# A three-stage sequence-mixing kernel: third result buffer in the middle stage, its loads issued by ScalarE, and the first MLP tile started before the stage's last group

### Which function is being tuned?

```python
B, S, D = 4, 4224, 192
# block 1: a 7-tap causal filter with softmax weights per token and head -> x
def _moe_ref(x, w_ch1, w_ch2):
    X = np.fft.fft(x, axis=1)
    X = np.fft.fft(X, axis=2)
    mixed = np.real(X).astype(np.float32)
    u = x + mixed
    mu = np.mean(u, axis=-1, keepdims=True)
    var = np.mean((u - mu) ** 2, axis=-1, keepdims=True)
    un = (u - mu) / np.sqrt(var + 1e-06)
    ch = np.maximum(un @ w_ch1, 0.0) @ w_ch2          # 192 -> 768 -> 192
    return (u + ch).astype(np.float32)
# block 3: theta = x @ w_theta; zr = x cos(theta), zi = x sin(theta);
#   u = x + w_tok_r @ zr + w_tok_i @ zi (4224 x 4224 each); out = u + relu(u @ w_ch)
```

### What was edited?

- A third result buffer `mst2`, on the memory of the tile buffers UR4 to UR7, with its own semaphore. Stage C's step 1, the first to load one of those, waits for all stores of stage B.
- The loads `traw` of groups 4 to 15 are issued by ScalarE instead of SyncE: one of a group's three transfers behind the last copy of the group four before it, the other two behind the first two copies of the following group.
- The x1 rows of tiles 0 to 3 are loaded at groups 0 to 2. The steps -3, -2 and -1 of SyncE move from group 10, group 12 and behind the stage to groups 6, 9 and 11.
- Mean and variance of tiles 0 and 1 follow groups 9 and 13 on VectorE; ScalarE normalizes tile 0 after group 11, and tile 1 after group 15.
- Tile 0 is transposed before the last group. That group takes its four parts in the order 1, 2, 3, 0, and `uh` and `ul` of tile 0 are made while its products run; then `mlp_up` of tile 0 follows, with waits for fewer of the last products.
- 30 products of 128 x 128 (`idn` with itself) into bank 7, which nothing reads, stand between the last product of stage A and the first of stage B.

The diff:

```diff
--- before.py
+++ after.py
@@ -212,7 +212,12 @@
         angle = alloc(C, "angle", [P, BD])
         zsc = alloc(C, "zsc", [P, 2, BD])
 
-        UR = [alloc(C, f"UR{k}", [P, B, D]) for k in range(8)]
+
+        UR = [alloc(C, f"UR{k}", [P, B, D]) for k in range(4)]
+        V = ExitStack()
+        mst2 = alloc(V, "mst2", [P, 4, B, D])
+        V.close()
+        UR += [alloc(C, f"UR{k}", [P, B, D]) for k in range(4, 8)]
         wth = alloc(C, "wth", [P, D], F32R)
         wtl = alloc(C, "wtl", [P, D], F32R)
         wts = alloc(C, "wts", [P, D], F32R)
@@ -232,7 +237,7 @@
         wt_raw = alloc(R, "wt_raw", [P, 2, D])
         R.close()
 
-        mst += [alloc(C, "mst1", [P, 4, B, D])]
+        mst += [alloc(C, "mst1", [P, 4, B, D]), mst2]
         w1t = alloc(C, "w1t", [P, F], F32R)
         wtt = alloc(C, "wtt", [P, D], F32R)
         C.close()
@@ -240,7 +245,8 @@
         b_zero, f_in = sem("b_zero"), sem("f_in")
         b_in = [sem(f"b_in{s}") for s in range(4)]
         g_ready, g_evac, m_ready = sem("g_ready"), sem("g_evac"), sem("m_ready")
-        m_out = [sem(f"m_out{s}") for s in range(2)]
+        m_out = [sem(f"m_out{s}") for s in range(3)]
+        x1_in = sem("x1_in")
         cw_in, cwh_ready, cwl_ready = sem("cw_in"), sem("cwh_ready"), sem("cwl_ready")
 
 
@@ -313,6 +319,17 @@
 
             return 64 * groups + (0 if k else 16)
 
+        def in_order(g):
+
+            return (1, 2, 3, 0) if g == NGB - 1 else (0, 1, 2, 3)
+
+        def part_t(g, part):
+
+            rows = traw[g % 4]
+            if part == 2:
+                return (rows[2:4].rearrange("p i b d -> p i (b d)"), t_scr[:, NT - 1, 4 * g:4 * g + 4, :])
+            return (rows[part:P:4].rearrange("p i b d -> p i (b d)"), t_scr[part, 0:NT - 1, 4 * g:4 * g + 4, :])
+
         up_bank = (2, 3, 4, 5, 2, 3)
 
 
@@ -465,18 +482,10 @@
             sp.dma_start(fs[:], f_seq).then_inc(s_const, 16)
             sp.dma_start(fc[:].rearrange("p b d -> p (b d)"), f_chan).then_inc(s_const, 16)
             sp.dma_start(fr[:], f_rest).then_inc(s_const, 16)
-            def load_t(g):
-                s = g % 4
-                for w in range(2):
-                    sp.dma_start(traw[s][w:P:4].rearrange("p i b d -> p i (b d)"),
-                                 t_scr[w, 0:NT - 1, 4 * g:4 * g + 4, :]).then_inc(b_in[s], 16)
-                sp.dma_start(traw[s][2:4].rearrange("p i b d -> p i (b d)"),
-                             t_scr[:, NT - 1, 4 * g:4 * g + 4, :]).then_inc(b_in[s], 16)
-
             def store_b(g):
-                rows = mst[g % 2][:].rearrange("p i b d -> p i (b d)")
+                rows = mst[g % 3][:].rearrange("p i b d -> p i (b d)")
                 tiles = m_scr[2 * g:2 * g + 2].rearrange("t (i w a) x -> w a (t i) x", i=2, w=2)
-                out_b = m_out[g % 2]
+                out_b = m_out[g % 3]
                 sp.wait_ge(m_ready, 4 * g + 4)
                 for w in range(2):
                     sp.dma_start(tiles[w], rows[w:P:4]).then_inc(out_b, 16)
@@ -527,7 +536,9 @@
                              t_scr[:, NT - 1, 4 * g:4 * g + 4, :]).then_inc(b_in[g], 16)
             for g in range(2, 4):
                 sp.wait_ge(b_zero, g + 1)
-                load_t(g)
+                for part in range(3):
+                    into, rows = part_t(g, part)
+                    sp.dma_start(into, rows).then_inc(b_in[g], 16)
 
             def load_pair(k, G):
                 sp.dma_start(wraw[k][:].rearrange("p a q m -> p (a q m)"),
@@ -554,6 +565,10 @@
             def load_u(n, s):
                 wait(sp, u_ready, n)
                 sp.dma_start(mbuf[:], m_scr[ds(n, 1)].rearrange("o p x -> p (o x)")).then_inc(m_in, 16)
+                if isinstance(n, int) and n < 4:
+
+                    sp.sem_inc(m_in, 64)
+                    return
                 wait(sp, y_out, 16 * (n - 5))
                 if isinstance(n, int) and n == NT - 1:
                     sp.dma_start(flat(tile(s)), x1_scr[S - P:S]).then_inc(m_in, 16)
@@ -573,7 +588,16 @@
                 sp.wait_ge(z_ready, n - 2)
                 sp.dma_start(z_scr[ds(2 * (n - 3), 2)].rearrange("q p x -> p q x"), zsc[:]).then_inc(z_out, 16)
 
+            def load_x1(n):
+                for part, c in quarters(n):
+                    sp.dma_start(flat(tile(n))[part], x1_rows[c:c + 1, 0:32, :].rearrange("o a x -> a (o x)")
+                                 ).then_inc(x1_in, 16)
+
             def step_c(n, s):
+                if isinstance(n, int) and n == 1:
+
+                    for k in range(3):
+                        sp.wait_ge(m_out[k], stored(k, (NGB + 2 - k) // 3))
                 if live(n + 3):
                     load_u(n + 3, s + 3)
                 if live(n - 2):
@@ -602,18 +626,20 @@
                 sp.wait_ge(x1_out[h], 16 * NG)
             for g in range(NGB):
 
-                if g == 10:
+                if g == 0:
+                    load_x1(0)
+                    load_x1(1)
+                if g == 1 or g == 2:
+                    load_x1(g + 1)
+                if g == 6:
                     for k in range(2):
                         sp.wait_ge(m_out[k], stored(k, 1))
                     step_c(-3, -3)
-                if g == 12:
+                if g == 9:
                     step_c(-2, -2)
+                if g == 11:
+                    step_c(-1, -1)
                 store_b(g)
-                if g + 4 < NGB:
-                    load_t(g + 4)
-            for k in range(2):
-                sp.wait_ge(m_out[k], stored(k, NGB // 2))
-            step_c(-1, -1)
             run_c(step_c, sp, 0)
             sp.wait_ge(y_ready, 2 * NT)
             for k in range(1, 3):
@@ -833,21 +859,13 @@
                         dve.wait_ge(x1_out[h], 16 * NG)
                 dve.memset(traw[s][:], 0.0).then_inc(b_zero, 1)
 
-            def group_b(j, s):
-                for i in range(4):
-                    q = 16 * j + 4 * s + i
-                    dve.wait_ge(g_evac, q + 1)
-                    even = mst[s % 2][:, i, :, 1:L]
+            def group_b(g):
+                for k, i in enumerate(in_order(g)):
+                    dve.wait_ge(g_evac, 4 * g + k + 1)
+                    even = mst[g % 3][:, i, :, 1:L]
                     hpart = bank[2 * i + 1][:, 0:4 * L].rearrange("p (b l) -> p b l", b=B)[:, :, 1:L]
-                    dve.tensor_tensor(mst[s % 2][:, i, :, D - 1:L:-1], even, hpart, ALU.subtract)
+                    dve.tensor_tensor(mst[g % 3][:, i, :, D - 1:L:-1], even, hpart, ALU.subtract)
                     dve.tensor_tensor(even, even, hpart, ALU.add).then_inc(m_ready, 1)
-
-            def step_b(j):
-                for s in range(4):
-                    group_b(j, s)
-
-            with dve.Fori(0, 3) as j:
-                step_b(j)
 
 
             def add_x2(m, s, i):
@@ -897,6 +915,31 @@
                 dve.tensor_tensor(z_at(zl, par, o, jj), z_of(o), f32(z_at(zh, par, o, jj)),
                                   ALU.subtract).then_inc(zlo_ready, 1)
 
+            def spread(n, s, k):
+                if k == 0:
+                    dve.wait_ge(u_ready, n + 1)
+                for b in (k, k + 1):
+                    dve.bn_stats(stats[:, b, :], tile(s)[:, b, :])
+
+            def variance(n):
+                dve.drain()
+                for b in range(B):
+                    dve.bn_aggr(mv[:, b, :], stats[:, b, :])
+                dve.drain()
+                wait(dve, un_ready, n)
+                dve.tensor_scalar(ve[:], mv[:, :, 1], 1e-6, None, ALU.add)
+                dve.tensor_scalar(shift_u[:], mv[:, :, 0], -1.0, None, ALU.mult)
+
+            def seed():
+                dve.drain()
+                dve.tensor_scalar(rstd[:].bitcast(I32), ve[:].bitcast(I32), -0.5, RSQRT_SEED,
+                                  ALU.mult, ALU.add).then_inc(seed_ready, 1)
+
+            def low_u(n):
+                dve.wait_ge(uh_ready, n + 1)
+                dve.tensor_tensor(ul1[:], bank[0][:], f32(uh1[:]), ALU.subtract)
+                dve.tensor_tensor(ul2[:], bank[1][:], f32(uh2[:]), ALU.subtract).then_inc(ul_ready, 1)
+
             def step_c(n, s):
                 if live(n - 1):
                     add_x2(n - 1, s - 1, 1).then_inc(x2_ready, 1)
@@ -904,31 +947,18 @@
                     if live(n):
                         hidden_low(n, k)
                     if live(n + 2) and k in (0, 2):
-                        if k == 0:
-                            dve.wait_ge(u_ready, n + 3)
-                        for b in (k, k + 1):
-                            dve.bn_stats(stats[:, b, :], tile(s + 2)[:, b, :])
+                        spread(n + 2, s + 2, k)
                     if live(n - 1) and k in (1, 2):
                         low_y(n, k - 1)
                     if z_part(n, k):
                         t, number = z_part(n, k)
                         low_z(t, 0, t, number)
                     if live(n + 2) and k == 3:
-                        dve.drain()
```

(143 more changed lines are left out.)

### Where does the old version spend its time?

One profiled execution on the slowest core, in us unless ns is written; L12 is line 12 of the kernel. 1 busy time (PEld: TensorE's weight loads), 2 busy tenths in 40 slices (PEclk: granted clock), 3 DMA queues, 4 the chain that ended last, 5 costly groups with the idle time before them and its releaser, 6 DMA issues.

```text
span 3137.0 us, 56961 instructions
## 1 busy us (share of the span) xinstructions
PE 3036.3 (97%) x17530; PEld 2871.1 (92%) x17530; DVE 2445.6 (78%) x4263; ACT 1322.6 (42%) x2474; POOL 1639.4 (52%) x1537
## 2 busy tenths in 40 slices
PE   6888889999999999999999999999999999999999
PEld 4666569989989899999999999999999999999999
DVE  8888667767788887878878787877878787877776
ACT  2223346666666443334334343433433343333443
POOL 7898026666776554535445454545445454553221
PEclk9999999999999999999999999999999999999999
DMA  7776742322333665656666666666656566565442
GB/s 244 273 278 213 257 142 102 127 101 102 120 127 112 226 233 209 238 215 225 232 221 228 219 232 215 232 225 219 238 202 238 209 239 223 216 233 175 129 151 66
DMA packets 213485, 618.44 MB, mean 197 GB/s; under 512 B 20324, under 2 KB 61540, under 8 KB 211236
## 3 DMA queue, kind: packets, MB, share of 16 engines
q1 hardware_dynamic: 203892, 603.58, 54.8%
q10 hardware_dynamic: 9440, 12.98, 1.4%
HBM read 399.82 MB, written 216.66 MB: 197 GB/s over the span
## 4 chain that ended last, share of the span: by engine, by line
PE 83%; POOLq 6%; DVE 4%; issue 3%; ACT 1%; POOL 1%; DVEq 1%; DMA 1%; ACTq 0%; SPq 0%
PE banks L1733 63%; PE banks L1567 10%; POOLq L1144 6%; PE banks L1671 4%; PE banks L1673 2%; PE banks L1657 1%; PE banks L1647 1%; PE banks L1649 1%; POOL head L1142 1%; PE banks L1810 1%; DVE hl L866 1%; DVE angle L880 1%; ACT un L1428 0%; DMA m_scr<-mst 0%; DVE wl L892 0%
## 5 line engine op out<-in xcount | busy, mean ns | idle before, releaser
L1733 PE MATMUL banks<-zh,wh 128*128 128x384 f32 x3828 | 1287.3, 336 | 7.4 <-DVE rbuf L948 3.7
L1733 PE MATMUL banks<-zh,wl 128*128 128x384 f32 x3828 | 1280.6, 335 | 0.0
L1733 PE MATMUL banks<-zl,wh 128*128 128x384 f32 x3828 | 1280.3, 334 | 0.0
L948 DVE TENSOR_TENSOR rbuf<-rbuf,banks 128x384 f32<-128x384 f32 x1161 | 642.0, 553 | 307.6 <-PE banks L1733 271.7
L1733 PEld LDWEIGHTS banks<-zh,wh 128*128 128x128 f32 x3828 | 719.8, 188 | 9.5 <-issue 5.1
L1733 PEld LDWEIGHTS banks<-zl,wh 128*128 128x128 f32 x3828 | 720.0, 188 | 0.0
L1733 PEld LDWEIGHTS banks<-zh,wl 128*128 128x128 f32 x3828 | 719.4, 188 | 0.0
L1177 POOL TENSOR_TENSOR wsum<-wraw 128x384 f32<-128x384 f32 x176 | 179.1, 1017 | 1015.7 <-DVE wl L892 883.3
L1385 ACT ACTIVATE wh<-wsum 128x384 fp32r<-128x384 f32 x704 | 370.8, 527 | 718.7 <-PE banks L1733 701.7
L1385 ACT ACTIVATE wh<-wraw 128x384 fp32r<-128x384 f32 x528 | 278.5, 528 | 504.2 <-PE banks L1733 502.7
L892 DVE TENSOR_TENSOR wl<-wsum,wh 128x384 fp32r<-128x384 f32 x664 | 444.3, 669 | 32.1 <-ACT wh L1385 3.2
(11 more groups left out here) (149 smaller groups left out, 4279.6 us busy)
## 6 DMA issues: line engine op xcount, KB each, us to landing
wraw<-w_pairs SPq DMA_DIRECT2D x176, 768.0 KB, 6.9
rbuf<-y_scr SPq DMA_DIRECT2D x175, 768.0 KB, 5.8
y_scr<-rbuf SPq DMA_DIRECT2D x159, 768.0 KB, 4.0
xin<-x_pad SPq DMA_DIRECT2D x22, 1728.0 KB, 8.5
z_scr<-zsc SPq DMA_DIRECT2D x33, 768.0 KB, 4.2
zraw<-z_scr SPq DMA_DIRECT2D x33, 768.0 KB, 7.5
x_scr<-x1s SPq DMA_DIRECT2D x22, 576.0 KB, 3.1
mbuf<-m_scr SPq DMA_DIRECT2D x33, 384.0 KB, 3.2
```

The source lines that it names most:

```text
L948: dve.tensor_tensor(part, part, dst(k, i), ALU.add).then_inc(r_done, 1)
L1733: last = pe.matmul(dst, l[w][:, q, :], r[par][:, operand, q, :], start=starts and q == 0 and t == 0, stop=q == 2 and t == 2, skip_group_ch ...
```

### How fast was the old version?

| | before |
| --- | --- |
| median of three runs | 3136.47 us |
| profiled execution | 3138.8 us (span 3137.0 us) |
| TensorE (PE) busy | 3036.3 us, 97% |
| VectorE (DVE) busy | 2445.6 us, 78% |
| GpSimd (POOL) busy | 1639.4 us, 52% |
| ScalarE (ACT) busy | 1322.6 us, 42% |
| granted TensorE clock, mean | 0.99 |
| TensorE's share of the chain that ended last | 83% |

### What was expected?

TensorE was taken to bound the kernel around the change. Gains of 1.4, 4.4 and 7.7 us summed to 13.5 us, which gave a forecast of 3123 us, range 3118 to 3131 us.

### Did it help?

Run time went down by 0.59%.

| | before | after |
| --- | --- | --- |
| median | 3137.24 us (5 runs, 3133.72 to 3140.15) | 3120.01 us (5 runs, 3116.38 to 3122.09) |
| profiled execution | 3138.8 us | 3118.56 us |
| TensorE busy | 3036.3 us | 3033.9 us |
| ScalarE busy | 1322.6 us | 1323.3 us |

The ratio of after to before is 0.9941, 95% interval 0.9928 to 0.9954. The medians differ by 17.2 us. The two profiled executions differ by 20.2 us, which is more than the medians show; the last products of stage A came 1.1 us earlier in the second one, and single executions of one kernel lay up to 11 us apart (the kernel before on another chip: 3133.06 to 3144.04 us, fifteen executions).

A forecast was written before the change was run, and what follows sets the result against it.

The forecast's parts named there:

- The hand-over into the MLP: From the first transpose to tile 1: 7.7 us of TensorE's idle and half-clock time removed out of 25.6 us.
- the wait of 2.06 us ahead of the MLP's second products: In the hand-over, ahead of the down products: this 2.06 us TensorE wait was claimed to stay.
- The idle time near the middle stage's end: Middle stage: the third buffer removes all 4.4 us, TensorE's 2.59 us wait and two half-clock products behind it.
- The unread products: Middle stage's start: they fill idle time to keep the clock up; half of 2.7 us counted, 1.4 us.
- The step that failed: Behind tile 1's start: TensorE is busy without a gap, so a microsecond gained earlier should reach the end.
- The rival: Middle stage: ScalarE's issues take 1.25 us each, groups stretch by 1.1 us, 17 us in all; chance of slower 0.04.

### Why was the prediction right in direction and range, and 3.0 us short?

The prediction was 3123.0 us with a range of 3118 to 3131 us; the kernel took 3120.01 us. It summed three gains to 13.5 us, taken from a median of 3136.47 us, and the medians of 3137.24 and 3120.01 us differ by 17.2 us.

**The hand-over into the MLP was named as the largest gain, at 7.7 us; the traces show 8.6 us.** This is the main cause of the outcome, half of the 17.2 us. From the first transpose of tile 0 to tile 1's first product TensorE took 25.6 us before and 17.0 us after, last group left out. The tile's operands are now split while the last group's products run, so TensorE no longer waits 3.43 us for them and does not run at half clock behind that wait. With the hand-over alone put back, tile 0 transposed and split behind the last group again, the kernel took 3125.97 us against 3120.01 us, and the stretch took 23.4 us. So 6.0 to 6.4 us are shown for the hand-over by itself; the other 2.2 us of the stretch came with the steps that had been moved earlier and stayed so, and which of them is open. The prediction also said that the wait of 2.06 us ahead of the MLP's second products stays. That detail was wrong: it fell to 0.98 us, and these 1.1 us are what the 7.7 us lacked.

**The idle time near the middle stage's end was counted at 4.4 us, all of it removed; it was worth 2.3 to 3.2 us.** One stop of 2.59 us with a low clock behind it became three stops of 1.07 us together. A second execution of the kernel before had three stops of 3.04 us in all and no low clock there, so the low clock was partly chance. Behind its first two products the stage's products took 85.5 and 84.6 us in these two executions (86.1 us in one of the kernel before with the unread products added) and 82.3 us after. The gain depends on the third buffer: with two buffers and the loads still issued by ScalarE, the kernel took 3131.08 us and TensorE stopped for 7.8 us. What a third buffer would give the kernel before, with nothing else moved, was not run.

**The unread products were counted at half of what a full clock would give, 1.4 us; they gave nothing that can be told from chance at that place.** The first two products took 4.2 us behind them. Without them two executions of the kernel before took 5.3 and 4.1 us. The unread products left 3.50 us idle ahead of the stage where about 3 us were counted (30 products of 0.21 us behind stage A's end at 315.88 us come to 322.2 us and not 322.6), and the granted clock fell to 0.50, that is 1.2 GHz. With 44 products instead of 30 only 0.44 us was left, the clock stayed at 1.00, and the two products took 2.7 us; the whole stage gained nothing by it (81.5 against 81.6 us to the transposes), nor did the kernel (3119.55 us). The Trainium skill ("TensorE: Matmul & The Clock Gate", section "What's actually happening") describes the low clock as the default that activity releases; the trace agrees, with 0.50 from 326 to 328 us, behind the idle time, and 0.98 from 328 to 330 us, once the products run.

**The step that failed is that TensorE runs without a gap behind tile 1, so that nothing there changes.** The trace of before had gaps there that were not read. Where the loop over the MLP's tiles starts its second pass, TensorE was idle for 1.73 us, did two products, and was idle for another 3.32 us, both with nothing that it waited for but its own instructions ("issue" in the profile), and ran at half clock behind that. First the kernel before, then the kernel after:

```profile
657.59 0.50 PE L1567 MATMUL banks<-uh,w1h 128*128 128x512 f32 x1 [1.73 <-issue]
657.93 0.40 PE L1567 MATMUL banks<-ul,w1h 128*128 128x512 f32 x1
661.64 0.80 PE L1567 MATMUL banks<-uh,w1l 128*128 128x512 f32 x1 [3.32 <-issue]
```

```profile
643.64 0.50 PE L1621 MATMUL banks<-uh,w1h 128*128 128x512 f32 x1 [1.46 <-issue]
643.98 0.40 PE L1621 MATMUL banks<-ul,w1h 128*128 128x512 f32 x1
644.22 0.39 PE L1621 MATMUL banks<-uh,w1l 128*128 128x512 f32 x1
```

A second execution of the kernel before had 1.32 and 3.82 us at the same two instructions. The kernel after, four kernels made from it by one change each, and the kernel before with the unread products added had one such span of 1.1 to 1.7 us. The stretch from tile 1 to the last stage took 580.3 and 580.2 us in the two traces of the kernel before, and 574.1 to 575.6 us in all others. That is 4.9 us between before and after. Three later waits of TensorE for VectorE, 0.94 to 0.99 us each, stand in both kernels and cancel. Adding the 30 unread products alone to the kernel before, which does no useful work and shifts the code, took the second span away and gave 3132.22 us against 3136.15 us.

The Trainium skill ("Runtime: NRT & Kernel Launch", section "Instruction fetch mechanics") says that instructions come in blocks, and that a taken branch to a block that isn't held makes the engine wait for a transfer. The place of the first span, at the loop's return, agrees with it; its length here was 1.1 to 1.7 us. That the second span is the edge of the next block fits the place, two products further on. The traces list transfers of the kind instruction, and they fit too: one of 0.02 MB started inside the second span in both traces of the kernel before (between 658.4 and 659 us in the first, 653.4 and 654.4 us in the second), while with the unread products added the corresponding one started between 656.6 and 657.4 us, with products running. But they do not say whose instructions they carry, so this cause of the second span stays argued; shown is that it goes when the code is shifted.

**The sum by the traces.** Stage B and the hand-over together took 116.3 and 114.0 us before and 103.5 us after, 10.5 to 12.8 us less. With the 4.8 to 4.9 us in the MLP's loop this is 15.3 to 17.7 us, and 17.2 us were measured. So the three forecast gains together came to less than their 13.5 us, and a gain that the forecast had at nothing made up for it. That it lies only 3.0 us off is in part luck: two terms were counted too high and one was missing. Without the loop's part the kernel would have taken some 3125 us (an estimate, 3120.0 and 4.9), still in the range.

**The rival, that ScalarE's issuing of the loads stretches every group and costs 17 us, did not come true, but the move of the loads was no gain either.** An issue on ScalarE's queue took 0.48 us in the median and not 1.25 us. What the move did was to delay the stores: ScalarE waited 19.8 us for them (16.2 and 18.3 us in two variants with the same queues and buffers), and with the loads back in SyncE's queue and the third buffer kept 1.6 us. TensorE then stopped nowhere in the middle stage, and the kernel took 3115.55 us (ratio to before 0.9927, interval 0.9911 to 0.9942, against 0.9941, 0.9928 to 0.9954). The transfers of a tile's rows, which stand in SyncE's queue in both, show the same crowding (the transfers, KB each, median us to landing, first the kernel after and then the one with SyncE's loads, 330 to 400 us):

```profile
mbuf<-m_scr SPq DMA_DIRECT2D x3, 384.0 KB, 9.8
```

```profile
mbuf<-m_scr SPq DMA_DIRECT2D x3, 384.0 KB, 5.7
```

The Trainium skill ("DMA: Bandwidth & Descriptors", section "Issuing engines are not separate DMA queues") says that transfers issued by different engines interleave on the same DMA engines, and that spreading them saves only issuing time. The traces agree in that spreading them brought no gain: the share of the DMA engines was 0.95 between 330 and 400 us after and 0.89 with SyncE's loads, while TensorE was busy for 68.9 and 70.0 us of these 70. That the stores land late because they share the engines with loads issued earlier is argued from this and was not isolated. Open too is how much of the 4.5 us between the two medians is real; the traces account for 1.4 us in the middle stage and 1.2 us between tile 1 and the last stage (574.1 against 575.3 us).

### What carries over to other kernels?

Ahead of a stage's last group, look for work whose operands the next stage waits for: splitting the first tile behind the last products of the old stage was worth 6 us here when put back alone. Read the idle spans marked "issue" before calling an engine gapless, and expect them to move when code is added or taken away; here 4.9 of 17.2 us came from there, and adding instructions of no use at one place tested it. Filling idle time to hold the clock did nothing while 3.50 us were left open, and held the clock but won no time when 0.44 us was left.

### What was not expected of the hardware?

- A span of 3.3 to 3.8 us, in which TensorE waits only for its own instructions, came and went with 60 matmuls (30 products) placed some 340 us earlier, and cost 5 to 6 us with the low clock behind it.
- The loads on a second issuing engine, with tile loads placed earlier too, went with waits of ScalarE for stores of 40.1 us where two buffers were kept, against 17.8 to 26.6 us in three traces with one queue, in which the DMA engines were already 0.80 to 0.85 busy between 330 and 400 us; with three buffers they were 19.8 us with the loads there and 1.6 us with them in SyncE's queue.
- The first two products of stage B took 5.3 and 4.1 us behind idle times of 10.0 and 9.7 us, 4.2 to 5.3 us (five executions) behind 2.7 to 3.6 us, and 2.7 us behind 0.44 us. Between some three and ten idle microseconds no difference was seen.
